# First tile of a convolution and two expert layers: TensorE sums the seven tap products while it transposes them

**Trace summary.** The page is one execution under the profiler, slowest core; times in us unless marked ns, Lnnn a source line. Parts: engine busy times, 40 slices in busy tenths (PEclk is TensorE's granted clock), DMA queues, the critical chain, the costliest instruction groups (busy, mean ns, idle before and its releaser), DMA issues.

```text
span 1184.8 us, 27469 instructions
## 1 busy us (share of the span) xinstructions
PE 1160.9 (98%) x10102; PEld 1064.1 (90%) x10102; DVE 855.5 (72%) x1200; ACT 751.5 (63%) x1298; POOL 729.0 (62%) x554
## 2 busy tenths in 40 slices
PE   5999999999999999999999999999999999999998
PEld 4776888899999999899899898998999999899997
DVE  6788586886868769587795868868587795866442
ACT  4876666656566576666656666565665666666564
POOL 6779666565655656556565555656556565665563
PEclk9999999999999999999999999999999999999999
DMA  7321001000010001000010000000001010000000
GB/s 198 101 67 34 2 18 35 18 33 0 17 33 17 33 0 41 9 17 33 13 37 0 17 33 17 33 0 17 33 17 33 0 50 0 13 0 14 2 1 27
DMA packets 15694, 31.60 MB, mean 27 GB/s; under 512 B 1462, under 2 KB 9780, under 8 KB 15664
## 3 DMA queue, kind: packets, MB, share of 16 engines
q1 hardware_dynamic: 15664, 31.19, 8.2%
HBM read 24.89 MB, written 6.29 MB: 26 GB/s over the span
## 4 chain that ended last, share of the span: by engine, by line
PE 92%; DVE 3%; POOL 2%; ACT 2%; SPq 1%; DMA 1%; issue 0%; DVEq 0%; ACTq 0%
PE h L359 26%; PE acc L408 18%; PE h L376 16%; PE acc L389 12%; PE acc L418 11%; PE acc L398 7%; POOL g_lo L1078 1%; DVE g_full L921 1%; DMA stage_out<-in_moe_w_out 1%; PE acc L458 1%; DVE tap L905 1%; PE acc L462 0%; ACT g_hi L657 0%; DVE pre L912 0%; ACT pre L638 0%
## 5 line engine op out<-in xcount | busy, mean ns | idle before, releaser
L1078 POOL TENSOR_TENSOR g_lo<-g_full,g_hi 128x512 fp32r<-128x512 f32 x511 | 686.2, 1343 | 441.5 <-ACT g_hi L657 441.0
L657 ACT ACTIVATE g_hi<-g_full 128x512 fp32r<-128x512 f32 x512 | 322.6, 630 | 108.5 <-PE acc L418 99.4
L925 DVE SCALAR_TENSOR_TENSOR g_full<-pre,h 128x512 f32<-128x512 f32 x256 | 174.2, 681 | 138.4 <-ACT pre L644 138.3
L912 DVE TENSOR_SCALAR pre<-h 128x512 f32<-128x512 f32 x240 | 165.8, 691 | 141.8 <-PE h L376 140.8
L641 ACT ACTIVATE pre<-pre 128x512 f32<-128x512 f32 x240 | 151.9, 633 | 168.7 <-DVE pre L912 167.0
L644 ACT ACTIVATE pre<-h 128x512 f32<-128x512 f32 x256 | 153.5, 599 | 128.8 <-PE h L376 125.2
L359 PE MATMUL h<-feed_hi,in_lo 64*128 64x512 f32 x512 | 204.0, 398 | 2.8 <-ACT feed_hi L671 1.5
L376 PE MATMUL h<-feed_hi,in_lo 64*128 64x512 f32 x512 | 203.6, 398 | 0.0
L389 PE MATMUL acc<-g_lo,out_tail 64*128 64x512 f32 x508 | 200.5, 395 | 2.5 <-POOL g_lo L1078 2.4
L376 PE MATMUL h<-feed_tail,in_tail_hi 64*128 64x512 f32 x512 | 202.1, 395 | 0.0
L389 PE MATMUL acc<-g_hi,out_tail 64*128 64x512 f32 x508 | 201.6, 397 | 0.0
(11 more groups left out here) (125 smaller groups left out, 3279.0 us busy)
## 6 DMA issues: line engine op xcount, KB each, us to landing
x_tile<-in_x SPq DMA_DIRECT2D x14, 960.0 KB
result<-o_tile SPq DMA_DIRECT2D x16, 384.0 KB, 2.3
stage_out<-in_moe_w_out SPq DMA_DIRECT2D x8, 384.0 KB, 3.9
stage_in<-in_moe_w_in SPq DMA_DIRECT2D x8, 256.0 KB, 2.8
gen<-in_weight_gen SPq DMA_DIRECT2D x16, 112.0 KB, 2.2
stage_tail<-in_moe_w_in SPq DMA_DIRECT2D x16, 64.0 KB, 2.9
stage_tail<-in_moe_w_in SPq DMA_DIRECT2D x8, 128.0 KB, 3.5
x_tile<-in_x SPq DMA_DIRECT2D x1, 768.0 KB
```

The lines of the kernel that those rows point to most:

```text
L657: nc.scalar.activation(g_hi[:, f % RING, :], g_full[:, f % RING, :], ACT.Copy).then_inc(hi_ready, 1)
L912: nc.vector.tensor_scalar(pre[:, f % RING, :], h_bank[f % RING][:, :], 0.0, None, ALU.min).then_inc(min_ready, 1)
L925: nc.vector.scalar_tensor_tensor(out=g_full[:, slot, :], in0=pre[:, slot, :], scalar=1.0, in1=h_bank[slot][:, :], op0=ALU.min, op1=ALU.mul ...
L1078: nc.gpsimd.tensor_tensor(g_lo[:, slot, :], g_full[:, slot, :], g_hi[:, slot, :].bitcast(F32), ALU.subtract).then_inc(lo_ready, 1)
```

**Timings so far.**

- time, median of 3 (lowest to highest): 1187.14 us (1186.41 to 1187.69)
- profiled execution: its time, its span: 1186.35 us, 1184.8 us
- busy share of the span: PE, DVE, ACT, POOL: 98%, 72%, 63%, 62%
- TensorE in the chain that ended last: 92%
- first tile's softmax weights ready: 5.54 us
- first matmul of the first layer starts: 18.16 us
- bytes moved by DMA: 31.60 MB

**Reference program.**

```python
w = exp(weight_gen - max(weight_gen, axis=-1)); w = w / (w.sum(-1) + 1e-9)
# x_unf[b, s, k] = x_padded[b, s + k], 7 taps, split into 8 heads of 24 features
x = einsum('bshk,bskhg->bshg', w, x_unf).reshape(8192, 192)
h = x @ w_in1;  x = where(h > 0, h, exp(min(h, 0)) - 1) @ w_out1
h = x @ w_in2;  out = (h * clip(h + 3, 0, 6) / 6) @ w_out2
```

**Modification.** In the first tile VectorE and GpSimd only multiply: each of the seven tap products goes to its own SBUF buffer, in a main piece (16 features of each head, 128x512) and a tail piece (8 of each head, 128x256). TensorE transposes each product and accumulates the seven in PSUM. So the main and tail features are now 16 and 8 of each head in all tiles; the rows of the first layer's input weights are loaded in that order, and the last two sums of the convolution in later tiles are cut by head. ScalarE rounds two parts of chunk 0, then the transposed tile, then the other six parts of chunks 0 and 1. The load of the output weights has a semaphore of its own, and the swapped tail rows are loaded in four transfers per chunk, where there were two. The matmuls on the identity ahead of the transposes are now 12 pairs, which wait only for the identity.

```diff
-WARM_FROM = 11
-WARM_TURNS = 22
-FIRST_TAPS = [6, 3, 2, 1, 0]
-FIRST_POOL_TAPS = [5, 4]
+WARM_PAIRS = 12
+FIRST_TAPS = [6, 5, 4, 2, 1]
+FIRST_POOL_TAPS = [3, 0]
+SUM_ORDER = [6, 5, 3, 4, 2, 0, 1]
...
             def load_chunk(c):
...
-                for u in range(2):
-                    sp.dma_start(by_step(stage_tail[0:tail, slot, :])[:, :, u, :], by_step(tail_rows)[:, :, 1 - u, :]
-                                 ).then_inc(done, 16)
+                if layer == 0:
+                    main_rows, tail_rows = head_rows(w_in1, 0, hid), head_rows(w_in1, 1, hid)
+                sp.dma_start(stage_in[:, slot, :], main_rows).then_inc(done, 16)
+                for f in range(chunk_steps):
+                    swapped = tail_rows[..., (f ^ 1) * P:((f ^ 1) + 1) * P]
+                    sp.dma_start(stage_tail[0:tail, slot, f * P:(f + 1) * P], swapped).then_inc(done, 16)
                 sp.dma_start(stage_tail[tail:P, slot, :], tail_rows).then_inc(done, 16)
                 sp.dma_start(stage_out[:, slot, :, :],
-                             w_out[layer][:, n * chunk_steps:(n + 1) * chunk_steps, :]).then_inc(done, 16)
+                             w_out[layer][:, n * chunk_steps:(n + 1) * chunk_steps, :]
+                             ).then_inc(stage_out_loaded[slot], 16)
...
@@ tensor
+            def add_lower(k, j):
+                return nc.tensor.matmul(acc[0][:, (j + 1) * P:(j + 1) * P + tail], tap_block(k, j)[lower],
+                                        identity[lower, 0:tail], start=k == SUM_ORDER[0] and j % 3 == 0 and j < 3,
+                                        stop=k == SUM_ORDER[-1], skip_group_check=True)
...
+            def sum_first_taps():
+                for n in range(taps + 1):
+                    now = [k for m, k in enumerate(SUM_ORDER) if m in (n - 1, n)]
+                    if n > 0:
+                        pe.wait_ge(sum_low, n)
+                        pe.wait_ge(sum_up, n)
+                    for k in now:
+                        if n < taps and k == SUM_ORDER[n]:
+                            tap_ready(k)
+                        low_blocks, up_blocks = ((0, 1, 2), (3, 4, 5)) if n % 2 == 0 else ((3, 4, 5), (0, 1, 2))
+                        for j, i in zip(low_blocks, up_blocks):
+                            low = add_lower(k, j)
+                            up = add_upper(k, i)
...
-            pe.wait_ge(att, WARM_FROM)
-            for _ in range(WARM_TURNS):
-                nc.tensor.transpose(acc_main[1][:, 0:P], identity[:, :], identity[:, :])
-            pe.wait_ge(att, ATT_OPS - 1)
-            turn_whole(x_block, 0, x_turned, (att, ATT_OPS))
+            for _ in range(WARM_PAIRS):
+                nc.tensor.matmul(acc_main[1][:, 0:tail], identity[lower, :], identity[lower, 0:tail], start=True, stop=True)
+                nc.tensor.matmul(acc_tail[1][:, 0:tail], identity[upper, :], identity[upper, tail:P], start=True, stop=True)
+            sum_first_taps()
@@ tensor, phase
-                        pe.wait_ge(stage_lo, 4 * (chunk0 + f // chunk_steps) + 2)
+                        pe.wait_ge(stage_lo, 4 * (chunk0 + f // chunk_steps) + 2 if chunk0 + f else 1)
@@ scalar
-            for n in range(8):
+            for n in range(2):
                 cut_weight(n)
             for part in range(4):
                 round_x(0, 0, 1, part)
+            for n in range(2, 8):
+                cut_weight(n)
@@ vector
-            convolve(0, [n for n in range(ATT_OPS) if n not in (14, 16, 17)])
+            convolve(0, range(6))
+            multiply_first()
@@ gpsimd
             for i in range(2):
-                nc.gpsimd.tensor_tensor(parts[i], *tap_shares(FIRST_POOL_TAPS[i], soft[:, :]), ALU.mult).then_inc(tap_pool, 1)
-            pool.wait_ge(tap_pool, 2)
-            nc.gpsimd.tensor_tensor(pool_taps[0], pool_taps[0], pool_taps[1], ALU.add).then_inc(tap_pool, 1)
+                if i == 1:
+                    pool.wait_ge(x_loaded, x_loads(0))
+                for part in range(2):
+                    nc.gpsimd.tensor_tensor(first_product(FIRST_POOL_TAPS[i], part),
+                                            *tap_part(FIRST_POOL_TAPS[i], soft[:, :], part), ALU.mult).then_inc(tap_pool, 1)
```

More of the change, by code:

```diff
@@ L136, in build_program @@
         o_tile = sb("o_tile", [P, tile_rows, d_model])
+        first_taps = dict(zip(FIRST_TAPS, [tap[:, 0, :], tap[:, 1, :], conv[:, :, :].rearrange("p r d -> p (r d)")] + [
+            pre[:, 2 * i:2 * i + 2, :].rearrange("p s c -> p (s c)")[:, 0:tile_rows * d_model] for i in range(2)]))
         pool_taps = [g_full[:, 2 * i:2 * i + 2, :].rearrange("p s c -> p (s c)")[:, 0:tile_rows * d_model]
                      for i in range(2)]
+        first_taps.update(zip(FIRST_POOL_TAPS, pool_taps))
         h_all = psum("h", [P, RING, cols])
@@ L145, in build_program @@
         soft_first = h_all[:, 0, 0:tile_rows * heads * taps]
-        conv_first = h_all[:, 1:3, :].rearrange("p b c -> p (b c)")[:, 0:tile_rows * d_model]
         acc = [psum(f"acc{i}", [P, 2 * cols]) for i in range(2)]
@@ L164, in build_program @@
         stage_loaded = [sem(f"stage_loaded{i}") for i in range(2)]
+        stage_out_loaded = [sem(f"stage_out_loaded{i}") for i in range(2)]
         stage_hi = sem("stage_hi")
@@ L183, in build_program @@
         last_lo = sem("last_lo")
+        sum_low = sem("sum_low")
+        sum_up = sem("sum_up")
         turn_low = sem("turn_low")
@@ L244, in tap_shares, with tap_part, first_product @@
             return rows_k, by_tap(shares)[:, :, k:k + 1].to_broadcast([P, groups, group])
+        head_main = P // heads
+        head_parts = (slice(0, head_main), slice(head_main, group))
+        def tap_part(k, shares, part):
+            rows_k, by_group = tap_shares(k, shares)
+            return rows_k[:, :, head_parts[part]], by_group[:, :, head_parts[part]]
+        def first_product(k, part):
+            return first_taps[k][:, (0, cols)[part]:(cols, cols + cols // 2)[part]].rearrange(
+                "p (n g) -> p n g", n=groups)
         def tail_out(side):
@@ L264, in _, with head_rows @@
         def _(sp):
-            def by_step(ap):
-                return ap.rearrange("p (c u k) -> p c u k", u=2, k=P)
+            def head_rows(w, part, hid):
+                return w.rearrange("(h g) c -> h g c", g=group)[:, head_parts[part], hid]
             def load_chunk(c):
@@ L274, in load_chunk @@
                 done = stage_loaded[slot]
-                sp.dma_start(stage_in[:, slot, :], w_in[layer][0:P, hid]).then_inc(done, 16)
-                tail_rows = w_in[layer][P:d_model, hid]
-                for u in range(2):
-                    sp.dma_start(by_step(stage_tail[0:tail, slot, :])[:, :, u, :], by_step(tail_rows)[:, :, 1 - u, :]
-                                 ).then_inc(done, 16)
+                main_rows, tail_rows = w_in[layer][0:P, hid], w_in[layer][P:d_model, hid]
+                if layer == 0:
[4 more added lines that the diff above has]
+                    sp.dma_start(stage_tail[0:tail, slot, f * P:(f + 1) * P], swapped).then_inc(done, 16)
                 sp.dma_start(stage_tail[tail:P, slot, :], tail_rows).then_inc(done, 16)
                 sp.dma_start(stage_out[:, slot, :, :],
-                             w_out[layer][:, n * chunk_steps:(n + 1) * chunk_steps, :]).then_inc(done, 16)
+                             w_out[layer][:, n * chunk_steps:(n + 1) * chunk_steps, :]
+                             ).then_inc(stage_out_loaded[slot], 16)
             def load_gen(t):
@@ L293, in load_x_first @@
                 if t:
-                    sp.wait_ge(tap_pool, 2)
+                    sp.wait_ge(tap_pool, 4)
                     sp.wait_ge(att, (t - 1) * ATT_OPS + ATT_X)
@@ L297, in load_x_first @@
                              ).then_inc(x_loaded if t else x_own, 16)
-                near = 0 if t else FIRST_TAPS[1]
+                near = 0 if t else halo // 2
                 if not t:
@@ L350, in first_lower @@
                     pe.wait_ge(g_ready, 2 * c + f % 2 - 3)
+                if part == 4 and isinstance(c, int) and c == 0:
+                    pe.wait_ge(stage_lo, 2)
                 if f == 0 and part == 0:
@@ L448, in z_block, with turn_whole @@
                                                                                  (j - tile_rows + 1) * P]
-            def turn_whole(block, side, done, tail_wait=None):
+            def turn_whole(block, side, done):
                 for j in range(blocks):
-                    if j == tile_rows and tail_wait is not None:
-                        pe.wait_ge(*tail_wait)
                     last = nc.tensor.transpose(acc[side][:, (j + 1) * P:(j + 2) * P], block(j), identity[:, :])
@@ L585, in z_turns, with tap_block @@
                             lambda: turn_half_done(n), lambda: turn_end(z_block, 1, z_turned))}.get
-            pe.wait_ge(id_ready, 1)
-            pe.wait_ge(att, WARM_FROM)
-            for _ in range(WARM_TURNS):
```

(70 more changed lines are left out.)

**Estimate beforehand.** The prediction took TensorE to bound the kernel after the first 25 us. A first matmul 4.5 to 5 us earlier, mostly given back at chunk 2, left 1187.1 - 1.1 = 1186.0 us, range 1182.8 to 1188.4.

**Effect.** Change in run time: +1.5%.

The changed kernel takes 1205.01 us (median of 4, 1204.61 to 1205.46) against 1187.41 us beside it: a ratio of 1.0153, 95% interval 1.0141 to 1.0164, so 17.6 us slower. The profiled execution took 1205.46 us, with a span of 1203.7 us, 18.9 us above that of before.

A forecast was written before the change was run, and what follows sets the result against it.

The forecast's parts named there:

- VectorE's adds go: At the start, VectorE keeps five products, 5.5 us from 5.54, done about 11 us; GpSimd's two end earlier.
- TensorE has only the last product left: First tile's sum on TensorE: last product costs near 1 us like old transposes; tile ready near 12.2 instead of 16.64.
- The overlap: First tile: TensorE works products off as they arrive, leaving only the last, near 1 us, after about 11 us.
- Most of an early start is given back at the load of chunk 2: Chunk 2's load after GpSimd's fourth cut: of 4.5 to 5 us earlier start, about 1 us remains, release near 22.5.
- The half clock returns behind that wait: TensorE idle behind chunk 2's wait: half clock costs about 1.5 us, later transfers 1; about 1188.5 us; slower 0.15.

**Why the prediction failed.**

The main cause of the slowdown is the price of the plain float32 matmul by which TensorE sums the products: with transposes in their place, at the same number, order and waits (the sum is then left out), the kernel took 1191.83 us instead of 1205.01. That is 13.2 of the 17.6 us.

- *VectorE's adds go, and its five products are done near 11 us; GpSimd's end earlier.* Right: 10.37 and 9.99 us.
- *TensorE has only the last product left, about the price of the old transposes, near 1 us; the tile is ready near 12.2.* This step failed. It took the price of a transpose for an instruction that isn't one. A transpose of a 64-row half takes one instruction, and pairs start every 0.105 us. The same half as a matmul that adds into PSUM takes two instructions, and pairs of matmuls start every 0.42 us, four times as long. The Trainium skill, in "TensorE: Matmul & The Clock Gate", section Terms, says that transpose mode is "4× faster for FP32"; the two measured paces agree (0.42 against 0.105 us). At the pace of the matmuls TensorE doesn't keep up with the products: they arrive within 4 us of one another, it needs 21.2 us for the seven, and the tile came at 30.2. In the kernel before no row had priced such a matmul: its products take operands rounded to fp32r, and every float32 matmul on the identity is a transpose. The diff wrote `matmul` where `transpose` stood, and that was the place to stop. The overlap was wrong beside the price: with transposes the last product was done at 11.14 us, and the tile still came only at 16.8, not at 12.2. The matmuls ahead of the sum held TensorE until about 9 us, and then each of the seven products took 1.05 us, 0.39 of it at the border between two groups. So of the 18.0 us from 12.2 to 30.25 the matmul's price made 13.4, and 4.6 were lost at a transpose's price too.
- *Most of an early start is given back at the load of chunk 2, which waits until GpSimd has cut the last of chunk 0's weights (its fourth cut), which now waits for ScalarE to round the tile first.* Right as a mechanism, mis-sized in one term. In the changed kernel ScalarE waits 4.24 us for chunk 2, and with its old order alone the kernel became 4.4 us faster (1200.61 us). The forecast let chunk 2 be released 5.5 to 6 us after its load is issued, for a net gain of 1 us. With transposes the fourth cut ended 4.8 us after the tile was ready (16.8 to 21.6), as the forecast had it, but from issue to rounding it took 6.6 us (21.61 to 28.21), and the kernel was 4.5 us slower than before with a tile that came no later than before. By these two numbers, as an estimate, a tile at 12.2 would have had chunk 2 at 23.6, against 23.55 in the kernel before: all of the early start would have been given back.
- *The half clock returns behind that wait and costs about 1.5 us; the time is then 1188.5.* It does return: the granted clock is 0.50 (1.2 GHz) from 44 to 50 us, after TensorE idled from 40.0 to 44.7. With the old order of ScalarE there is no such idle time and the clock stays at 1.00. But between the changed kernel and the one with the old order chunk 2's first rounding lies 4.30 us apart and the times 4.4 us, which leaves little for the half clock. What it costs by itself was not isolated.
- *1186.0 us, 1182.8 to 1188.4.* Missed on the slow side, at 1205.01. With transposes and the old order together the kernel took 1188.49 us, with a ratio of 1.0009 (1.0000 to 1.0019) to before: without the two causes 1.2 us is left, at most 2.3 by the interval, for everything else that was changed, the split by head and the longer row of transfers among it.

The 12 pairs of identity matmuls ahead of the sum cost something beside that: without them the tile came 2.15 us earlier and the kernel took 1203.08 us. That is 1.9 us less; the single gains of 13.2, 4.4 and 1.9 us come to more than the 17.6, so they don't simply add. Whether a tile that is really ready at 12 us would gain anything was not tried.

**What to carry to other kernels.**

Before work is moved onto the engine that is the limit, find a row that prices this very kind of instruction: a transpose through the identity and a matmul by the identity look alike, and in float32 one is two instructions at twice the pitch of the other's one. Work that is free on idle engines (adds on VectorE) may cost more on TensorE even while TensorE is idle, if it stands on the chain at the start. And where an engine is to work products off as they arrive, compare its time for each with the pace at which they come: here 1.05 us even as transposes, for seven that arrive within 4 us. When an engine's order of work is changed to serve one consumer sooner, follow what its later items release: here a rounding that was put behind the tile held back a load until 35.06 us that could go out at 16.27.

**What the runs showed of the hardware.**

- A plain float32 matmul, accumulating or not, appears as two instructions, in pairs of 64-row halves at 0.21 us each; a float32 transpose of the same block as one at 0.105 us, both at a granted clock of 1.00.
- Switching the row halves between the blocks of one PSUM region, with a wait for both halves, cost about 0.40 us a time in both forms (from start to start 0.61 against 0.21 us with matmuls, and 0.49 against 0.105 us with transposes, 15.69 to 16.18).
- The sum ran at the full clock also without any matmuls ahead of it: its first instruction was at 6.93 us, the next 0.24 us later, and from there the pace was 0.21 us, at a granted clock of 1.00.
